# Late probabilities, queries and keys turned by VectorE in 32 by 32 squares

**Trace summary.** One profiled execution on the slowest core, in us unless ns is written; L12 is line 12 of the kernel. 1 busy time (PEld: TensorE's weight loads), 2 busy tenths in 40 slices (PEclk: granted clock), 3 DMA queues, 4 the chain that ended last, 5 costly groups with the idle time before them and its releaser, 6 DMA issues.

```text
span 965.0 us, 19544 instructions
## 1 busy us (share of the span) xinstructions
PE 925.8 (96%) x7688; PEld 709.1 (73%) x7688; DVE 651.3 (67%) x1391; ACT 602.4 (62%) x1189; POOL 89.6 (9%) x103
## 2 busy tenths in 40 slices
PE   6788897899999999999999999999999999999997
PEld 5577776677777777777777777777777777787664
DVE  5699869888866766666666676666766756673432
ACT  3797778777665666666666666656666655654443
POOL 1511411100000000000000000000000000000000
PEclk9899999999999999999999999999999999999999
DMA  9992521212110111011111111011101000000000
GB/s 261 299 296 70 137 54 36 53 48 67 36 34 23 23 15 28 29 23 14 24 33 23 15 22 34 23 15 25 34 2 34 4 23 1 3 12 12 1 23 22
DMA packets 96890, 46.65 MB, mean 48 GB/s; under 512 B 62176, under 2 KB 92960, under 8 KB 96800
## 3 DMA queue, kind: packets, MB, share of 16 engines
q1 hardware_dynamic: 96512, 45.41, 18.2%
q10 hardware_dynamic: 288, 0.00, 0.0%
HBM read 40.64 MB, written 4.72 MB: 47 GB/s over the span
## 4 chain that ended last, share of the span: by engine, by line
PE 81%; DVE 11%; issue 3%; DMA 2%; ACT 1%; SPq 1%; POOL 0%; DVEq 0%; ACTq 0%; POOLq 0%
PE psum L721 18%; PE psum L723 17%; PE psum L722 17%; PE psum L819 6%; PE psum L821 6%; PE psum L820 6%; PE psum L698 3%; DVE w_lo L1208 3%; PE psum L651 3%; PE psum L677 2%; DVE temps L1259 2%; DVE temps L1252 2%; DMA temps<-moe_w_in 1%; DVE score L1171 1%; PE psum L611 1%
## 5 line engine op out<-in xcount | busy, mean ns | idle before, releaser
L721 PE MATMUL psum<-x_hi,w_hi 128*128 128x256 f16 x576 | 158.7, 275 | 2.8 <-DVE x_lo L1192 2.5
L721 PE MATMUL psum<-g,w_hi 128*128 128x256 f16 x576 | 157.5, 273 | 3.5 <-issue 2.6
L722 PE MATMUL psum<-x_lo,w_hi 128*128 128x256 f16 x576 | 158.1, 274 | 0.0
L723 PE MATMUL psum<-x_hi,w_lo 128*128 128x256 f16 x576 | 158.0, 274 | 0.0
L721 PE MATMUL psum<-late,w_hi 128*128 128x256 f16 x576 | 157.0, 273 | 0.8 <-DVE late L1323 0.8
L722 PE MATMUL psum<-g,w_hi 128*128 128x256 f16 x576 | 157.4, 273 | 0.0
L723 PE MATMUL psum<-g,w_lo 128*128 128x256 f16 x576 | 157.4, 273 | 0.0
L723 PE MATMUL psum<-late,w_lo 128*128 128x256 f16 x576 | 157.0, 273 | 0.0
L722 PE MATMUL psum<-late,w_hi 128*128 128x256 f16 x576 | 157.0, 273 | 0.0
L975 ACT ACTIVATE temps<-psum,small 128x512 f32<-128x512 f32 x72 | 49.3, 684 | 139.7 <-PE psum L723 139.7
L1171 DVE CUSTOM_DVE_ANT_0 score<-psum,rel 128x256 f32<-128x256 f32 (+1 forms) x134 | 47.7, 393 | 100.0 <-PE psum L651 80.7
(11 more groups left out here) (144 smaller groups left out, 1872.1 us busy)
## 6 DMA issues: line engine op xcount, KB each, us to landing
late<-moe_w_in SPq DMA_DIRECT2D x13, 512.0 KB, 5.5
v_in<-v SPq DMA_DIRECT2D x19, 256.0 KB, 2.9
q_in<-q SPq DMA_DIRECT2D x16, 256.0 KB, 3.1
k_in<-k SPq DMA_DIRECT2D x16, 256.0 KB, 3.7
out<-final SPq DMA_DIRECT2D x16, 256.0 KB, 2.0
late<-moe_w_out SPq DMA_DIRECT2D x7, 512.0 KB, 3.9
w_hi<-moe_w_out SPq DMA_DIRECT2D x6, 512.0 KB, 6.2
w_lo<-moe_w_out SPq DMA_DIRECT2D x6, 512.0 KB, 7.2
```

The lines of the kernel that those rows point to most:

```text
L721: pe.matmul(out_ap, ws[0], ms[0], start=first, stop=False, skip_group_check=True)
L722: pe.matmul(out_ap, ws[0], ms[1], start=False, stop=False, skip_group_check=True)
L723: return pe.matmul(out_ap, ws[1], ms[0], start=False, stop=last, skip_group_check=True)
```

**Starting point.**

| what | value |
|---|---|
| median of three executions | 965.68 us (965.5 to 967.47) |
| the profiled execution's own time | 966.79 us |
| its span | 965.0 us |
| mean granted TensorE clock | 0.991 |
| TensorE busy | 925.8 us (96%) |
| TensorE weight loads busy | 709.1 us (73%) |
| VectorE busy | 651.3 us (67%) |
| ScalarE busy | 602.4 us (62%) |
| GpSimd busy | 89.6 us (9%), of it 56.2 us the normalisation, 969 ns mean of one |
| chain that ended last | PE 81%, DVE 11%, issue 3%, DMA 2% |
| DMA packets, data | 96890, 46.65 MB |
| q_in, k_in loads | 16 each of 256 KB, 3.1 and 3.7 us from issue to landing |

**Task.**

```python
scores = scale * (q @ k.T) + bias            # kept where 0 <= pos_q - pos_k < 128, else -1e9
attn = softmax(scores)                       # over keys, denominator + 1e-9
x = (attn @ v), heads side by side           # (2304, 512)
h = x @ w_in                                 # (2304, 2048)
g = (a0 + a1 h + a2 h^2 + a3 h^3) / (1 + |b0| |h| + |b1| h^2 + 1e-6)
y = g @ w_out                                # (2304, 512)
h2 = y @ w2_in
g2 = where(h2 > 0, h2, exp(min(h2, 0)) - 1)
out = g2 @ w2_out                            # (2304, 512)
```

**Patch.** From stage 14 on the probabilities are not turned by TensorE. VectorE transposes each 32 by 32 square of a unit's 128 by 512 probabilities, from one buffer into another; SyncE writes the result to DRAM and reads it back in four transfers, so that each square lands on the partitions of its keys. Queries and keys of blocks 7 to 17 are loaded by squares (32 transfers a block) to where a transpose within the squares leaves them turned; GpSimd scales the queries before VectorE turns them. The copies out of PSUM by ScalarE and VectorE for these go away, and so do the waits that the shared PSUM banks needed. Some transfers are moved within SyncE's order.

```diff
+SQ, QUADS = 32, P // 32
...
+DIRECT = sum(not turned_late(u) for u in range(UNITS))
...
+EARLY = sum(not late_block(g) for g in range(BLOCKS))
...
+def qk_loads(g):
+    return sum(2 * (1 if n < EARLY else QUADS * QUADS) for n in range(g + 1))
...
+SQUARES_IN = ((0,), (1, 2), (3,))
...
+        prob_rows = nc.dram_tensor("prob_rows", (2, P, 4 * P), fp32, kind="Internal").ap()
+        squares = prob[:, 0, :, :].rearrange("p h c -> p (h c)")
+        probT_squares = probT[:, :, :, :].rearrange("p h j c -> p (h j c)").rearrange("p (a m) -> p a m", a=QUADS)
...
-        def turn_bank(u):
-            return (ps_b if turned_late(u) else ps_o[0]).rearrange("p (h j c) -> p h j c", h=2, j=2)
+        turn_bank = ps_o[0].rearrange("p (h j c) -> p h j c", h=2, j=2)
         def pv_bank(u):
             return ps_a[:, 2 * P:3 * P] if valued_late(u) else ps_o[1][:, 0:P]
         def q_bank(g):
-            bank = ps_b if late_block(g) else ps_y[1] if 0 < g and FIRST + 4 * g <= 0 else ps_o[0]
+            bank = ps_y[1] if 0 < g and FIRST + 4 * g <= 0 else ps_o[0]
...
+        def prob_of(u):
+            return prob[:, 1 if turned_late(u) else u % 2]
+        def chunk(g, j):
+            return (own(g) // P + len(places(g)) - 1 - j) % 2
+        def turned(g, h, j, mine):
+            c = 2 * h + chunk(g, j)
+            return probT_squares[:, mine, c * SQ:(c + 1) * SQ]
...
+            def load_squares(g, part):
+                if part == 0 and g > EARLY:
+                    sp.wait_ge(qT_ready, g)
+                    sp.wait_ge(kT_ready, g)
+                elif part == 0:
+                    sp.wait_ge(q_turned, g)
+                    sp.wait_ge(k_turned, g)
+                for n in SQUARES_IN[part]:
+                    b, at = (g // QB, g % QB * P + n * SQ) if g < FULL else (batches(g)[n * SQ // TAIL], QB * P + n * SQ % TAIL)
+                    for src, dst in ((q, q_in), (k, k_in)):
+                        for a in range(QUADS):
+                            to = dst[a * SQ:(a + 1) * SQ].rearrange("r (p n c) -> r p n c", p=PAIRS, n=QUADS)[:, :, n]
+                            heads = src[b, :, at:at + SQ, a % 2 * SQ:(a % 2 + 1) * SQ].rearrange("(p h) r c -> h r p c", h=2)
+                            sp.dma_start(to, heads[a // 2]).then_inc(qk_loaded, 16)
...
+            def rows_to_dram(u):
+                sp.wait_ge(squares_turned, u - DIRECT + 1)
+                if u >= DIRECT + 2:
+                    sp.wait_ge(rows_back, 16 * QUADS * (u - DIRECT - 1))
+                sp.dma_start(prob_rows[u % 2], squares).then_inc(rows_out, 16)
+            def rows_from_dram(u):
+                sp.wait_ge(rows_out, 16 * (u - DIRECT + 1))
+                sp.wait_ge(pv_done, u)
+                left = prob_rows[u % 2].rearrange("(a c) (b m) -> b c a m", a=QUADS, b=QUADS)
+                for b in range(QUADS):
+                    sp.dma_start(probT_squares[b * SQ:(b + 1) * SQ], left[b]).then_inc(rows_back, 16)
...
             for s in range(FIRST, LAST + 3):
+                u = s - FIRST
+                bouncing = (s - Y_BOUNCE) % FS == 0 and 0 <= (s - Y_BOUNCE) // FS < TILES - 1
+                if s == LATE:
+                    rows_to_dram(DIRECT)
+                if bouncing:
+                    peaks_to_dram((s - Y_BOUNCE) // FS)
+                if DIRECT < u <= UNITS:
+                    rows_from_dram(u - 1)
...
                 for g in range(3, BLOCKS):
-                    if FIRST + 4 * g - 5 == s:
+                    if FIRST + 4 * g - 5 == s and not late_block(g):
                         load_qk(g)
-                    if g <= FULL and FIRST + 4 * g - 4 == s:
+                    if late_block(g) and 0 <= s - (FIRST + 4 * g - 4) < len(SQUARES_IN):
+                        load_squares(g, s - (FIRST + 4 * g - 4))
+                    if g <= FULL and FIRST + 4 * g - (4 if FIRST + 4 * g - 3 <= LATE else 3) == s:
                         load_v(g)
-                    if g >= FULL and FIRST + 4 * g == s:
+                    if g >= FULL and FIRST + 4 * g + 1 == s:
...
+                if DIRECT < u < UNITS:
+                    rows_to_dram(u)
+                if (s - U2 - FS) % FS == 0 and 0 <= (s - U2 - FS) // FS < TILES:
+                    store((s - U2 - FS) // FS, 0)
...
+            def scale_queries(g):
+                pool.wait_ge(qk_loaded, 16 * qk_loads(g))
+                heads = q_in[:, :].rearrange("p (n c) -> p n c", n=PAIRS)
+                pool.tensor_tensor(heads, heads, q_scale.unsqueeze(2).broadcast_to([P, PAIRS, P]),
+                                   ALU.mult).then_inc(q_scaled, 1)
...
+                for g in range(EARLY, BLOCKS):
+                    if FIRST + 4 * g - 1 == s:
+                        scale_queries(g)
...
                 if p == 0:
                     pe.wait_ge(qT_ready, g + 1)
                     pe.wait_ge(kT_ready, g + 1)
+                    if late_block(g):
+                        pe.wait_ge(keys_kept, sum(EARLY <= n <= g for n in KEPT))
                 if u >= 1:
                     pe.wait_ge(biased, u)
                 if 0 < u + FIRST <= LATE:
                     pe.wait_ge(top_done, sum(at < u + FIRST for at in TOP_AT))
-                if u >= 2 and turned_late(u - 2):
-                    pe.wait_ge(pcopied, u - 1)
...
-                pe.wait_ge(pcopied, u + 1)
+                if turned_late(u):
+                    pe.wait_ge(rows_back, 16 * QUADS * (u - DIRECT + 1))
+                else:
+                    pe.wait_ge(pcopied, u + 1)
                 if p == 0:
                     for slot in ([g % RING] if g < FULL else range(RING)):
                         pe.wait_ge(v_loaded[slot], 16 * loads(slot, g))
                 if valued_late(u):
                     pe.wait_ge(biased, min(u + 2, UNITS))
-                    pe.wait_ge(kT_ready, made[3])
                 if u >= 1:
                     pe.wait_ge(x_ready, u)
                 seen = places(g)
...
                     for h in range(2):
                         c, to = (2 * p + h) * D, pv_bank(u)[h * D:(h + 1) * D]
                         if slot is not None:
-                            last = pe.matmul(to[:, 0:P], v_in[:, slot, c:c + D], probT[:, h, j, :],
+                            parts = turned(g, h, j, slice(0, QUADS)) if turned_late(u) else probT[:, h, j, :]
+                            last = pe.matmul(to[:, 0:P], v_in[:, slot, c:c + D], parts,
                                              start=j == len(seen) - 1, stop=j == 0, skip_group_check=g >= FULL)
                             continue
                         for i in range(2):
-                            mine = slice(i * TAIL, (i + 1) * TAIL)
-                            last = pe.matmul(to[:, mine], v_in[:, kept_value(g, i), c:c + D], probT[:, h, j, mine],
+                            mine, quads = slice(i * TAIL, (i + 1) * TAIL), slice(i * TAIL // SQ, (i + 1) * TAIL // SQ)
+                            last = pe.matmul(to[:, mine], v_in[:, kept_value(g, i), c:c + D], turned(g, h, j, quads),
                                              start=False, stop=i == 1, skip_group_check=True)
...
-                    if u - 1 < UNITS:
-                        turn()
                     up2(up_2, 1)
                     down2(down_2, 0)
                     if s == (TILES - 1) * FS + Y_PEAK:
                         y_over()
-                    next_queries()
                     down2(down_2, 1)
                     down1(down, 0)
-                    prep_keys()
...
                 act.wait_ge(biased, u + 1)
-                if u >= 2:
+                if u > DIRECT:
+                    act.wait_ge(squares_turned, u - DIRECT)
+                elif u >= 2:
                     act.wait_ge(pturned, u - 1)
                 for h in range(2):
                     at = 2 * (u % 2) + h
-                    last = act.activation(prob[:, u % 2, h, 0:nk], score_of(u)[:, h, 0:nk], ACT.Exp,
+                    last = act.activation(prob_of(u)[:, h, 0:nk], score_of(u)[:, h, 0:nk], ACT.Exp,
                                           scale=-1.0, bias=lowest[:, at:at + 1], accum_out=total[:, at:at + 1])
...
-                    if u - 1 < UNITS:
-                        copy_probs()
                     if s - U2 < STEPS:
                         evac2(s - U2)
                     if s < STEPS:
                         log_exp(s)
-                    next_keys()
...
+            def turn_squares(u):
+                nk, _ = scores(u // 4)
+                n, count = nk // P, nk // SQ * 2
+                wait_probs(dve, u)
+                if u == DIRECT:
+                    dve.wait_ge(pturned, DIRECT)
+                else:
+                    dve.wait_ge(rows_out, 16 * (u - DIRECT))
+                of_heads = squares.rearrange("p (b h j r) -> p h j b r", b=QUADS, h=2, j=2)
+                rows = prob_of(u).rearrange("p h (j b c) -> p h j b c", j=2, b=QUADS)
+                if n == 2:
```

(72 more changed lines are left out.)

**Effect.** The edit saved 1.8% of the run time.

The changed kernel takes 949.3 us (median of four executions, 947.07 to 949.65) beside 965.91 us for the kernel before (four, 965.5 to 967.47). The ratio is 0.9824, with a 95% interval of 0.9812 to 0.9836. The profiled execution took 947.07 us with a span of 945.3 us, 19.7 us less than the 965.0 us of before; it was the shortest of the four.

The account below looks back on a forecast made before the run. TensorE was taken to bound the kernel: 965.7 us less 29.2 us for 268 transposes leaves 936.5 us; with 3 to 4 us charged for VectorE in stages 14 to 20 and the start, the forecast was 940 us, range 935 to 955.

Parts of the forecast that it names:

- The main cause: TensorE, 245 to 760 us: it sets the time; 268 transposes leaving its queue, 0.11 us each, are worth 29.2 us.
- The price of VectorE's passes: VectorE per stage: a unit's turn adds 0.69 us; busy time goes from about 8.2 of 12.3 us to 9.2 of 11.7.
- VectorE as the reason for what is lost: Stages 14 to 20, weight pieces still being split: VectorE nearly fills the stage; 3 to 4 us charged, including the start.
- The bounce through DRAM and SyncE's queue: A unit's probabilities through DRAM: two transfers of about 3 us each have most of a stage, so nothing charged.
- The way to the other side: Square turns and waits, or 32 small loads, add 1 us to all 48 stages: about 1,010 us; chance of slower 0.09.

**Why the prediction was right in its direction and its range, and 9 us below the time.**

The forecast was 940 us, from 935 to 955: 29.2 us for the transposes that leave TensorE, less 3 to 4 us. Measured were 949.3 us, so the gain is 16.6 us and not 25.7.

**The main cause: right.** The change takes 268 fp32 transposes of 128 by 128 off an engine that was busy for 514.87 of the 515 us from 245 to 760 us, and that is what made the kernel faster. The price was read as 0.11 us each from the distance between a unit's first transpose and the next matmul, and the stages confirm it: 12.21 to 11.77 us without four of them, 13.09 to 11.78 without twelve. With 180 of them put back as work that nothing reads, the kernel took 965.1 us, against 949.3 for the changed kernel and 966 for the one before. (It comes so near to the kernel before although 88 transposes, worth 9.6 us, stay away, because the losses told below, about as large, stay too.) Reading the duration of one (0.27 us) for its price would have given 73 us.

The Trainium skill, page "TensorE: Matmul & The Clock Gate", Part 4, gives about 275 ns for a bf16 transpose within a kernel; this trace's duration for fp32, 273 ns in the mean from 245 to 760 us, agrees, but back to back they cost 0.11 us each.

**The price of VectorE's passes: right.** Forecast 0.69 us, measured 0.70 for probabilities and queries and 0.67 for keys. VectorE was forecast to be busy for 9.2 us of an 11.7 us stage; it was for 8.8 of 11.8 (383.49 of 515 us), partly because its ELU pass became shorter (mean 805 to 650 ns in that stretch), which no run took apart. The squares are turned one by one, and the kernel takes the rest of the way through DRAM. The Trainium skill, page "VectorE: DVE Perf Modes", section "The three transpose paths", says that VectorE turns a grid of separate 32 by 32 blocks, and the kernel's write and read back of the rows are built on that.

**VectorE as the reason for what is lost: too large, and not where most was lost.** The prediction charged 3 to 4 us, for a VectorE that is nearly full while weight pieces are still being split, and for the start. Stages 14 and 15 together do come out longer than before, 21.35 against 21.00 us, where one unit's turn, 0.44 us, should have been saved: 0.8 us. The profile there shows TensorE waiting 0.9 us for a pass of VectorE's (0.3 before), but 0.8 us for bounced rows too, so not all of it is VectorE's. Stages 16 to 20 saved all that their transposes are worth. And with every turn of probabilities done twice, some 33 us more VectorE work, the kernel took 953.3 us, only 4 us more than the 949.3 of the change. Some 3.3 us of that execution's loss stood in stages 14 to 20: they have little room left, but the change itself still fitted.

**The bounce through DRAM and SyncE's queue: this step failed.** The prediction gave the rows most of a stage for two transfers of about 3 us and charged nothing. The transfers are short as a rule (2.0 us for the write in the median); what takes the time is that SyncE's queue is one line. Two places cost most of what is missing. First, the v rows of the last tail block, which the change moved behind the 0.5 KB write of the y peaks (the prediction did not look at these moves), came 3.1 us late, and TensorE, after that idle stretch, ran 3.4 us at the 1.2 GHz level: 4.67 us. With these loads put ahead of that write alone the stage fell from 16.68 to 12.01 us and the kernel from 949.3 to 945.5 us. Second, 16 loads of 16 KB, 0.43 us of issue each in the median, standing behind the peaks' broadcast, kept a finished write of rows from leaving for 10 us, and TensorE waited 2.5 us: 2.6 us by the stage's length. With the 32 small loads of a block replaced by whole ones the wait was gone and the kernel took 945.0 us. The prediction had named these loads, but as something that would lengthen all stages or none.

**A term that the sum lacked.** In each eighth stage a matmul waits for VectorE's copy of an output tile. The transposes had filled that wait, so taking them off saved nothing there: three stages with four transposes and two with two, 1.8 us. With VectorE's copy put ahead of its denominator pass these stages became 0.44 to 0.47 us shorter (stage 24: 11.81 to 11.35 us), and with the transposes put back five of the seven waits went; the other two stand in stages that never had a turn.

**The account.** 268 transposes are worth 29.2 us, and the profiled spans differ by 19.7 us, so 9.5 us are missing. The tail rows (4.7), the late write of rows (2.6), the filled waits (1.8) and the start (0.8) make 9.9 us. Two differences ahead of the first changed stage cancel in this pair, and that is luck: the first product starts 1.4 us later in the changed kernel (49.3 against 47.9 us; 48.4 to 51.8 over the seven profiles after the change), and the interval up to stage 8 is 1.4 us shorter. There TensorE idles 2.5 us in both, but only the kernel before then runs 3.4 us at a granted clock of 0.50. The 0.4 us between 9.9 and 9.5 no run took apart.

The median gained 16.6 us, less than the profiled pair: the profiled execution was the shortest of its four by about 2 us. The waits for bounced rows vary, 2.8 to 7.7 us over the profiles of kernels with small loads, and stages 16 to 20 took 59.4 to 60.7 us in three of those, kernels that differ from the changed one only in orders of issue, where the changed kernel's own profile has 58.3. That makes it likely that the rows hold this difference too, but no profile of a 949 us execution of the changed kernel exists, and this stays argued.

**The way to the other side** was that the square turns and their waits, or the 32 small loads ahead of the bounce, would make every stage longer than TensorE's share. The loads did it in one stage of the profiled execution; otherwise it did not come: from stage 23 to 59 no stage is longer than before, and most are shorter by the time of TensorE's transposes.

**What to carry to other kernels.**

Price an operation on a pipelined engine by the distance to the next start, then look for waits that it fills: those stages give nothing back. When work moves to another engine with a detour through memory, lay out the one issue queue stage by stage, with the issue time of each transfer and with each wait in front of it. Here a transfer with a deadline had to stand ahead of a small write whose landing the queue waits for, and many small loads held it up as a wait does.

**What the runs showed of the hardware that was not expected.**

A write of 128 pieces of 4 bytes to DRAM is far slower than one of 256 KB. In the kernel before, from the view of its line:

```profile
L423 SPq DMA_DIRECT2D y_rows<-small x8: 326/579/620, 153.5 to 822.9; - x8
...
DMA to landing us min/median/max: 6.8/7.4/8.2
```

The 256 KB write of the turned rows lands after 2.0 us in the median. But in five of the seven profiles after the change, one of these 49 writes, sent 0.9 to 1.7 us ahead of a write of peaks, took 8.9 to 10.2 us. And transfers issued behind that small write were themselves late: with the v loads behind it, ahead of the broadcast, the last two took 7.76 us to issue, where 1.50 us was enough ahead of it. What in the queue or the memory holds them was not tried.

Loads of 16 KB in 128-byte pieces take as long to issue as loads of 256 KB: 0.43 us in the median for queries and for keys, beside 0.38 to 0.59 us for whole rows (medians of q, v and k in the changed kernel). It is the number of transfers that fills the queue here, not their bytes.

TensorE's clock: 3.1 us of idle time within an otherwise full stretch were followed by about 3.4 us at the 1.2 GHz level, although the granted clock still read 1.00 while the engine was idle. The length of the idle time alone does not tell what follows. Behind 1.85 us, at the same place in a kernel whose v rows were sent somewhat earlier, the clock fell to 0.50 for 3.4 us; behind 2.5 us, in stage 21 and at stage 8 of the changed kernel, it stayed at 1.00; behind the same 2.5 us at stage 8 of the kernel before, it fell to 0.50, and the stage took 1.4 us more. One microsecond behind that last idle time, first of the kernel before, then of the changed one:

```profile
122.00:123.00 1.00, 1.00 (x6) 0.75 (x5) 0.00 (x0) 0.00 (x0) 0.00 (x0) 0.50 1.14 277
```

```profile
122.00:123.00 1.00, 1.00 (x12) 0.89 (x10) 0.82 (x2) 0.00 (x0) 0.00 (x0) 1.00 1.20 290
```
